# The second block's two layers by Strassen's method over pairs of token tiles

## Chip, cores and metric

One core of a Trainium2 chip runs the whole program. The metric is the device time of one execution in microseconds (us). Engines: PE (TensorE, matmuls), DVE (VectorE), ACT (ScalarE), POOL (GpSimd), and SP, which only starts transfers here.

## What is computed

Three stages on 4608 tokens of 512 features, all in fp32. Chunked attention (64 heads of 576 keys, chunks of 64) gives `x`; then two dense blocks follow, cut to this:

```python
x = attention(q, k, v)                                  # [4608, 512]
a = x @ w1;  b = x @ w2                                 # [4608, 1024] each
y = (a * b @ w3) @ w_out                                # first block,  [4608, 512]
h = y @ w_in                                            # second block, [4608, 2048]
g = np.maximum(h, 0) + alpha * np.minimum(h, 0)         # PReLU, alpha per feature
out = g @ w_out2                                        # [4608, 512]
```

## The kernel before

Features lie on the 128 partitions, tokens along them, in 9 tiles ("groups") of 512 tokens. An fp32 operand is split in a high part that TensorE takes as it is and a low rest: ACT copies the high part, DVE subtracts it from the whole. `product` (from L273) makes each block product of three matmuls, high x high (L276), low x high (L277), high x low (L280), each of 128 columns of weights by 512 tokens.

The first stage ("fold") multiplies `w3` by the first block's `w_out`. Then the first block runs group by group (`phase_a`): per step f of eight, 12 matmuls for a, 12 for b, DVE's product of both, and 12 that add into y; between them lies the attention of the next group: `scores` (L291), `transpose_probs` (L304), `attend` (L316) and DVE's softmax. y goes to device memory as `y_dram`. TensorE, ACT, DVE run `phase_a` as a loop of two groups per turn, the last group apart.

The second block (`phase_b`) again goes group by group, with both layers interleaved: per hidden block f of 16, `hidden(f)` makes 12 matmuls into one of four PSUM banks, DVE makes the PReLU from the bank in two instructions, L679 (min with 0, times alpha) and L681 (max with 0, plus the first), ACT copies the high part (L547), DVE subtracts (L576), and `output(f - 2)` makes 12 matmuls that add into four banks of 512 output features each for 128 tokens. ACT copies these out at the end of a group (L557) and stores them (L559). The hidden values never leave the chip. TensorE runs phase_b as a loop of two groups per turn too. The split weights of both layers (`wio`, 16 x 8 KiB a partition) stay in SBUF; ACT and DVE split them at the end of the first block and in the first group of the second.

The order of work is each engine's own program with counting semaphores written by hand: an engine waits in place, and what stands behind the wait in its program waits too. SP's transfers keep the order in which they are written.

Of the kernel before, what the change touches and what calls it, by code (L numbers as in the profile page):

```python
# [13 lines left out]
HI, LO = 0, 1  # L33


def attention_bilinear_prelu(
# [24 lines left out]
    STAGES = 4  # L61

    C1, C2, A0, B0 = 0, FA, 2 * FA, 3 * FA
    B_EARLY = 4

    def slot(r):
        return r % RAW_SLOTS if r < B0 else r % 2
# [7 lines left out]


# [4 lines left out]
    assert PAIRS == 4 and TOK == 512 and FA == 8 and FB == 16 and KX == 4 and NY == 4  # L81

    with ExitStack() as ctx:
# [5 lines left out]
        def sem(name):  # L89
# [3 lines left out]

# [8 lines left out]
        k_bd = [at(f"k_bd{i}", 176 + 4 * i, [CH, P]) for i in range(2)]  # L102
        shifted = at("shifted", 184, [CH, D])
        exps = at("exps", 186, [CH, D])
        probs = at("probs", 188, [TOK])
        probs_t = at("probs_t", 190, [CP, 2, P])
        raw = [at(f"raw{i}", o, [W]) for i, o in enumerate((196, 200, 144, 148))]

        wo = [at(f"wo{f}", 112 + 4 * f, [2, TOK], F32R) for f in range(FA)]
        w3t = [at(f"w3t{i}", 32 + 4 * i, [2, TOK], F32R) for i in range(W3T_SLOTS)]  # L110

        wio = [at(f"wio{f}", 164 + 8 * f if f < B_EARLY else 8 * (f - B_EARLY), [2, W], F32R)
               for f in range(FB)]
        y_hl = [at(f"y_hl{i}", 112 - 16 * i, [2, NY, TOK], F32R) for i in range(2)]
        y_in = at("y_in", 156, [NY, TOK])
        g_hl = [at(f"g_hl{i}", 128 + 4 * i, [2, TOK], F32R) for i in range(4)]
        o_sb = at("o_sb", 144, [TS, TOK])
        g_sb = [at(f"g_sb{i}", 152 + 2 * i, [TOK]) for i in range(2)]

        ident = at("ident", 204, [P])  # L120
        alpha_sb = at("alpha_sb", 204.5, [FB])
        row_max = at("row_max", 204.625, [CH])
        row_sum = at("row_sum", 204.75, [CH])
        row_den = at("row_den", 204.875, [CH])
        row_inv = at("row_inv", 205, [CH])

        bank = [ctx.enter_context(nc.psum_tensor(f"bank{i}", [P, TOK], F32)) for i in range(8)]
        BANK_A, BANK_B, BANK_S, BANK_T = 4, 5, 6, 7

# [37 lines left out]
        y_loaded = sem("y_loaded")  # L167
        y_hi_ready = sem("y_hi_ready")
        y_lo_ready = sem("y_lo_ready")
# [3 lines left out]
        g_hi_ready = sem("g_hi_ready")  # L173
        g_lo_ready = sem("g_lo_ready")
        out_ready = sem("out_ready")
        out_copied = sem("out_copied")
        out_stored = sem("out_stored")


        sp_turn = sem("sp_turn")  # L180
        pool_turn = sem("pool_turn")
# [3 lines left out]

        @block.sync
        def _(sp):
            def load_pair(g, hp):
                s = hp % STAGES
                n = PAIRS * g + hp  # L190
                if not (isinstance(n, int) and n < STAGES):

                    sp.wait_ge(heads_ready, n - STAGES + 1)
                    sp.sem_inc(sp_turn, 1)
                sp.dma_start(stage[s][:, :, :], qkv[g, hp]).then_inc(stage_loaded[s], 16)
# [8 lines left out]
            def load_y(g):  # L204
                if isinstance(g, int):
                    sp.wait_ge(y_stored, 16 * (g + 2))
                if not (isinstance(g, int) and g == 0):
                    sp.wait_ge(y_lo_ready, NY * g)
                    sp.sem_inc(sp_turn, 1)
                sp.dma_start(y_in[:, :, :], y_dram[g]).then_inc(y_loaded, 16)  # L210

            for f in range(FA):
                load_raw(C1 + f, w3t_wo[f], W)
                if f % 2:
                    load_pair(0, f // 2)
                if f == 0:
                    sp.dma_start(alpha_sb[:, :], alpha).then_inc(alpha_loaded, 16)
            for f in range(FA):
                load_raw(C2 + f, w3t_rest[f], TOK)
            for f in range(FA):  # L220
                load_raw(A0 + f, w_ab[f].rearrange("p a k c -> p (a k c)"), W)
                if f % 2:
                    load_pair(1, f // 2)
            with sp.Fori(1, GROUPS - 1) as t:
                for hp in range(PAIRS):
                    load_pair(t + 1, hp)

            sp.wait_ge(heads_ready, PAIRS * GROUPS)
            load_y(0)
            for f in range(FB):  # L230
                load_raw(B0 + f, w_in_out[f], W)
                if f == 4:
                    load_y(1)
            sp.wait_ge(y_stored, 16 * (GROUPS + 1))
            with sp.Fori(2, GROUPS) as t:
                load_y(t)


        @block.gpsimd
        def _(pool):  # L240
# [10 lines left out]
            def build(g, hp):  # L251
                s = hp % 2
                n = PAIRS * g + hp
                pool.wait_ge(stage_loaded[hp], 16 * (g + 1))
                if not (isinstance(n, int) and n < 2):
                    pool.wait_ge(scores_ready, n - 1)
                pool.sem_inc(pool_turn, 1)
                for h in range(2):
                    part = slice(D * h, D * h + D)
                    nc.gpsimd.tensor_copy(  # L260
                        k_bd[s][part, :, part],
                        stage[hp][part, 1, :].rearrange("p (c k) -> p c k", k=D),
                    ).then_inc(diag_built, 1)

            for hp in range(PAIRS):
                build(0, hp)
            with pool.Fori(0, GROUPS - 1) as t:
                for hp in range(PAIRS):
                    build(t + 1, hp)


        @block.tensor
        def _(pe):  # L273
            def product(dst, stat, mov, first, last, wait_lo=None):

                nc.tensor.matmul(dst, stat(HI), mov(HI), start=first, stop=False)  # L276
                nc.tensor.matmul(dst, stat(LO), mov(HI), start=False, stop=False)  # L277
                if wait_lo:
                    wait_lo()
                return nc.tensor.matmul(dst, stat(HI), mov(LO), start=False, stop=last)  # L280

            def scores(g, hp):

                n = PAIRS * g + hp
                pe.wait_ge(stage_loaded[hp], 16 * (g + 1))
                pe.wait_ge(diag_built, 2 * (n + 1))
                if not (isinstance(n, int) and n == 0):
                    pe.wait_ge(shifted_ready, n)
                for c in range(CH):
                    half = D * (c % 2)  # L290
                    mm = nc.tensor.matmul(bank[BANK_S][half:half + D, P * (c // 2):P * (c // 2) + P],  # L291
                                          stage[hp][:, 0, D * c:D * c + D], k_bd[hp % 2][:, c, :],
# [3 lines left out]
            def transpose_probs(g, hp):  # L296
                n = PAIRS * g + hp
                pe.wait_ge(ident_ready, 1)
                pe.wait_ge(probs_ready, n + 1)
                if not (isinstance(n, int) and n == 0):  # L300
                    pe.wait_ge(probs_t_ready, n)
                    pe.wait_ge(x_lo_ready, n)
                for j in range(CP):
                    mm = nc.tensor.transpose(bank[BANK_T][:, P * j:P * j + P], probs[:, P * j:P * j + P],  # L304
                                             ident[:, :])
                mm.then_inc(transposed, 1)

            def attend(g, hp):


                n = PAIRS * g + hp
                pe.wait_ge(probs_t_ready, n + 1)
                v = stage[hp][:, 2, :].rearrange("p (j h d) -> p j h d", h=2, d=D)
# [8 lines left out]
            for s in range(2 * FA):  # L322
# [3 lines left out]
                for i, b in enumerate(banks_of[half]):  # L326
                    if (s, i) in SCORES_AT:
                        scores(0, SCORES_AT.index((s, i)))
                    if (s, i) in TRANSPOSE_AT:
                        transpose_probs(0, TRANSPOSE_AT.index((s, i)))  # L330
                    if (s, i) in ATTEND_AT:
                        attend(0, ATTEND_AT.index((s, i)))
                    if half == 1 and f == 0 and i >= 2:
                        pe.wait_ge(w3o_lo_ready, b + 1)
                    mm = product(bank[b][:, :], lambda e: w3t[s % W3T_SLOTS][:, e, P * i:P * i + P],
# [5 lines left out]
            def phase_a(t, par, with_attention):  # L341
# [402 lines left out]
```

## Time and profile before

| | |
|---|---|
| median of 3 runs (lowest to highest) | 1547.98 us (1547.87 to 1548.39) |
| profiled execution | 1547.35 us, span 1545.5 us |
| granted TensorE clock, mean | 0.996 |
| matmuls | 7536 (an fp32 one counts twice) |
| fold, first block, second block from | 0, 65, 758 us |

The span is the time from the first to the last instruction. A matmul's end is modelled and overlaps the next, so its pace is read from the number in a stretch, not from the mean length. "Idle before" names what released the engine.

### The profile page before, as it was taken

What the parts mean: (1) busy time and instruction counts of PE and PEld (TensorE: products, weight loads), DVE (VectorE), ACT (ScalarE), POOL (GpSimd) and SP (SyncE); (2) the same over time, 40 slices, a digit from 0 to 9 for tenths busy, and PEclk for the clock granted to TensorE, in tenths of its full rate; (3) what the DMA queues carried; (4) which work ended last, traced back from release to release, by engine and by line L of the source; (5) the groups of instructions that cost most, each with busy time, mean ns of one, the idle gap of its engine ahead of it and who ended that gap; (6) DMA issues with size and microseconds to landing.
All of it is one profiled execution on the core that took longest, in us unless ns stands there. A gap on an engine that the chain in (4) does not pass through costs nothing.

```text
span 1545.5 us, 18721 instructions
## 1 busy us (share of the span) xinstructions
PE 1521.0 (98%) x7536; PEld 1248.1 (81%) x7536; DVE 598.2 (39%) x920; ACT 369.5 (24%) x669; POOL 48.9 (3%) x81
## 2 busy tenths in 40 slices
PE   7999989999999899999999999999999999999998
PEld 6788878887888788888888888888888888888887
DVE  5543323332333233333364443433434443433433
ACT  4433222322222222222222111111212111111211
POOL 2100000000000000000000000000000000000000
PEclk9999999999999999999999999999999999999999
DMA  6421111111111101011231000010101000010000
GB/s 231 157 89 69 42 70 42 69 41 70 42 65 45 70 21 61 28 55 50 101 109 69 1 28 27 0 54 0 54 0 54 0 27 27 0 54 0 28 0 28
DMA packets 18926, 76.44 MB, mean 49 GB/s; under 512 B 2224, under 2 KB 2224, under 8 KB 16560
## 3 DMA queue, kind: packets, MB, share of 16 engines
q1 hardware_dynamic: 12384, 56.64, 10.6%
q10 hardware_dynamic: 6480, 18.88, 3.1%
q8 instruction: 51, 0.84, 0.2%
q14 instruction: 11, 0.09, 0.0%
HBM read 56.63 MB, written 18.87 MB: 49 GB/s over the span
## 4 chain that ended last, share of the span: by engine, by line
PE 97%; issue 1%; DMA 1%; ACT 1%; DVE 0%; SPq 0%; ACTq 0%
PE bank L276 31%; PE bank L277 30%; PE bank L280 30%; PE bank L316 2%; PE bank L291 2%; PE bank L304 1%; DMA raw<-w3t_wo 1%; ACT probs_t L469 0%; DVE w3t L576 0%; DVE wo L576 0%; ACT o_sb L557 0%; SPq L202 0%; DVE probs L605 0%; DVE shifted L594 0%; DVE row_sum L597 0%
## 5 line engine op out<-in xcount | busy, mean ns | idle before, releaser
L679 DVE TENSOR_SCALAR g_sb<-bank,alpha_sb 128x512 f32<-128x512 f32 x144 | 108.2, 751 | 434.7 <-PE bank L280 434.7
L276 PE MATMUL bank<-x,wab 128*128 128x512 f32 x576 | 233.4, 405 | 12.0 <-issue 12.0
L547 ACT CAST g_hl<-g_sb 128x512 fp32r<-128x512 f32 x144 | 89.6, 622 | 593.4 <-DVE g_sb L681 593.4
L277 PE MATMUL bank<-x,wab 128*128 128x512 f32 x576 | 226.8, 394 | 0.0
L280 PE MATMUL bank<-x,wab 128*128 128x512 f32 x576 | 226.6, 393 | 0.0
L276 PE MATMUL bank<-wio,g_hl 128*128 128x512 f32 x576 | 224.1, 389 | 0.0
L280 PE MATMUL bank<-wio,g_hl 128*128 128x512 f32 x576 | 224.1, 389 | 0.0
L280 PE MATMUL bank<-y_hl,wio 128*128 128x512 f32 x576 | 224.1, 389 | 0.0
L277 PE MATMUL bank<-wio,g_hl 128*128 128x512 f32 x576 | 224.1, 389 | 0.0
L276 PE MATMUL bank<-y_hl,wio 128*128 128x512 f32 x576 | 224.1, 389 | 0.0
L277 PE MATMUL bank<-y_hl,wio 128*128 128x512 f32 x576 | 224.1, 389 | 0.0
L276 PEld LDWEIGHTS bank<-x,wab 128*128 128x128 f32 x576 | 109.4, 190 | 39.6 <-issue 18.6
L280 PEld LDWEIGHTS bank<-x,wab 128*128 128x128 f32 x576 | 109.4, 190 | 23.7
L277 PEld LDWEIGHTS bank<-wio,g_hl 128*128 128x128 f32 x576 | 108.2, 188 | 22.5
L280 PEld LDWEIGHTS bank<-y_hl,wio 128*128 128x128 f32 x576 | 108.2, 188 | 22.5
L276 PEld LDWEIGHTS bank<-wio,g_hl 128*128 128x128 f32 x576 | 108.1, 188 | 22.6
L276 PEld LDWEIGHTS bank<-y_hl,wio 128*128 128x128 f32 x576 | 108.2, 188 | 22.4
L277 PEld LDWEIGHTS bank<-x,wab 128*128 128x128 f32 x576 | 109.6, 190 | 20.6
L277 PEld LDWEIGHTS bank<-y_hl,wio 128*128 128x128 f32 x576 | 108.0, 188 | 22.4
L280 PEld LDWEIGHTS bank<-wio,g_hl 128*128 128x128 f32 x576 | 108.0, 188 | 22.3
L648 DVE TENSOR_TENSOR ab<-bank,a_sb 128x512 f32<-128x512 f32 x72 | 49.6, 688 | 188.6 <-PE bank L280 188.6
L276 PE MATMUL bank<-ab_hl,w3o 128*128 128x512 f32 x288 | 113.0, 392 | 0.0
(56 smaller groups left out, 1478.7 us busy)
## 6 DMA issues: line engine op xcount, KB each, us to landing
stage<-qkv SPq DMA_DIRECT2D x36, 768.0 KB, 4.5
y_dram<-y_out ACTq DMA_DIRECT2D x9, 1024.0 KB, 3.9
y_in<-y_dram SPq DMA_DIRECT2D x9, 1024.0 KB, 4.8
out<-o_sb ACTq DMA_DIRECT2D x36, 256.0 KB, 2.0
raw<-w_in_out SPq DMA_DIRECT2D x16, 512.0 KB, 3.3
raw<-w3t_wo SPq DMA_DIRECT2D x8, 512.0 KB, 6.3
raw<-w_ab SPq DMA_DIRECT2D x8, 512.0 KB, 3.5
raw<-w3t_rest SPq DMA_DIRECT2D x8, 256.0 KB, 2.7
```

Source lines behind the costliest of these rows:

```text
L276: nc.tensor.matmul(dst, stat(HI), mov(HI), start=first, stop=False)
L277: nc.tensor.matmul(dst, stat(LO), mov(HI), start=False, stop=False)
L280: return nc.tensor.matmul(dst, stat(HI), mov(LO), start=False, stop=last)
L291: mm = nc.tensor.matmul(bank[BANK_S][half:half + D, P * (c // 2):P * (c // 2) + P], stage[hp][:, 0, D * c:D * c + D], k_bd[hp % 2][:, c, : ...
L304: mm = nc.tensor.transpose(bank[BANK_T][:, P * j:P * j + P], probs[:, P * j:P * j + P], ident[:, :])
L316: mm = nc.tensor.matmul(bank[BANK_T][D * h:D * h + D, P * j:P * j + P], v[:, j, h, :], probs_t[:, j, h, :], start=True, stop=True)
L547: nc.scalar.copy(g_hl[f % 4][:, HI, :], g_sb[f % 2][:, :]).then_inc(g_hi_ready, 1)
L648: nc.vector.tensor_tensor(ab[f % 2][:, :], bank[BANK_B][:, :], a_sb[f % 2][:, :], ALU.mult).then_inc(b_free, 1)
L679: nc.vector.tensor_scalar(g, h, 0.0, alpha_sb[:, f:f + 1], ALU.min, ALU.mult).then_inc(neg_ready, 1)
```

## The change

The second block's tiles are taken in four pairs, tile 8 alone. Per pair a layer's left operand (tokens x features) and its weights are cut in 2 x 2 blocks and multiplied by the Strassen-Winograd form: seven block products instead of eight, and sums of blocks before and after. The layers run apart: all of layer 1 (four pairs, then tile 8 in the old way), with g and the sums that layer 2 wants written to device memory (`g_dram`, five blocks per pair and feature block; `g_alone`), then all of layer 2, which reads them back.

Sums of weights are made during the first block, groups 1 to 6: SP loads four blocks, POOL makes four sums (`sum_blocks`), ACT and DVE split them in two pieces, SP stores them; 16 times. SBUF then holds all weights of one layer (`r3`, later `r4`). All loops are unrolled, in every engine; the attention has three staging slots instead of four and one softmax tile instead of three.

*Layer 1.* A round (`gi`, 32 of them) is one pair p and one feature block f of eight: products 1, 4, 5, 6, 2, 3, 7, each two block products, 42 matmuls in all, on four PSUM banks, the other four in the next round. Products 6, 3, 7 and 2 add onto banks; so ACT copies products 1, 4, 5 and the bank after 6 to SBUF (`copy_c`, into a ring `c_t` of seven slots). DVE adds the banks to the copies (`combine`) and makes the PReLU in place (`prelu`). POOL makes two sums of the results (`sum_g`), SP stores five blocks per round. In the last round of a pair ACT and DVE split the next pair's seven left operands (`l_hi`, `l_lo`), whose sums POOL makes (S1 and S3 early, S2 and S4 in that round).

*Layer 2.* A pair takes 28 chunks of 12 matmuls. ACT and DVE split each chunk's left operand into a ring of four (`lo_hi`, `lo_lo`), four chunks ahead, from b16 (2 MB) and blocks of 1 MB streamed through two slots; POOL makes S2 and S4 in b16 from the streams. The result has features on partitions, so TensorE transposes it in four fp32 pieces per 128 tokens (`transpose_out`), and ACT copies and stores it (`copy_out`).

The core of the diff (of `Fori` loops and waits only what is spoken of):

```diff
+ORDER = (1, 4, 5, 6, 2, 3, 7)
-    STAGES = 4
+    STAGES = 3
+    CRING = 7
...
         @block.gpsimd
+            def sum_g(gi):
+                pool.wait_ge(g_ready, 4 * gi + 4)
...
+                c1, c4, c5 = (c_t[(4 * gi + k) % CRING] for k in range(3))
+                nc.gpsimd.tensor_tensor(s1_g[:, :], c4[:, :], c5[:, :], ALU.add).then_inc(g_sum_ready, 1)
+                pool.wait_ge(g_sum_ready, 2 * gi + 1)
+                nc.gpsimd.tensor_tensor(c4[:, :], c1[:, :], c4[:, :], ALU.subtract).then_inc(g_sum_ready, 1)
...
         @block.tensor
-            with pe.Fori(0, GROUPS - 1, 2) as t:
-                phase_a(t, 0, True)
-                phase_a(t + 1, 1, True)
-            phase_a(GROUPS - 1, 0, False)
+            for t in range(GROUPS):
+                phase_a(t)
...
+                    dst = {1: X, 4: WW, 5: Y, 6: X, 2: Z, 3: Y, 7: X}
...
+                        pe.wait_ge(h_ready, 4 * (gi - 1))
+                    for j, pr in enumerate(ORDER):
+                        if f == 0:
+                            pe.wait_ge(l_hi_ready, NP * p + j + 1)
+                            pe.wait_ge(l_lo_ready, NP * p + j + 1)
+                        if pr in (6, 3, 7):
+                            pe.wait_ge(c_ready, 4 * gi + {6: 1, 3: 3, 7: 4}[pr])
+                        for k in range(2):
+                            mm = product(bank[dst[pr]], lambda e: r3[f][:, pr - 1, e, P * k:P * k + P],
+                                         lambda e: lt[j][:, e, k, :], k == 0 and pr in OPENS, k == 1, more=pr not in OPENS)
+                        mm.then_inc(prod_done, 1)
...
+        COPY_BANK = {1: (0, 0), 4: (1, 3), 5: (2, 1), 6: (3, 0)}
...
         @block.scalar
+            def copy_c(gi, pr):
+                k, b = COPY_BANK[pr]
+                n = 4 * gi + k
+                act.wait_ge(prod_done, NP * gi + ORDER.index(pr) + 1)
+                old = n - CRING
+                if old >= 0:
+                    act.wait_ge(c_stored[n % CRING], 16 * (n // CRING))
+                    if old % 4 == 0:
+                        act.wait_ge(g_sum_ready, 2 * (old // 4) + 2)
...
+                nc.scalar.copy(c_t[n % CRING][:, :], bank[bb + b]).then_inc(c_ready, 1)
...
+            for gi in range(1, FH * TPAIRS):
+                p, f = divmod(gi, FH)
+                for j, pr in enumerate(ORDER):
+                    if pr in COPY_BANK:
+                        copy_c(gi, pr)
+                    if f == FH - 1:
+                        if p < TPAIRS - 1:
+                            l_hi(p + 1, j)
...
         @block.vector
+            def prelu(u, c, src, f):
...
+                nc.vector.tensor_scalar(neg[:, :], src, 0.0, alpha_sb[:, f:f + 1], ALU.min,
+                                        ALU.mult).then_inc(neg_ready, 1)
+                dve.wait_ge(neg_ready, u + 1)
+                nc.vector.scalar_tensor_tensor(out=c, in0=src, scalar=0.0, in1=neg[:, :], op0=ALU.max,
+                                               op1=ALU.add).then_inc(g_ready, 1)
...
+                for j in range(4):
+                    refill_lo(j)
+                combine(gi, 0, 1, 2, ALU.add, 5, 1)
+                act_on(0, 0, f)
+                refill_lo(4)
+                combine(gi, 3, 6, 1, ALU.add, 6, 4)
+                act_on(1, 3, f + FH)
+                refill_lo(5)
+                combine(gi, 1, 4, 0, ALU.subtract, 7, 4)
+                combine(gi, 2, 5, 0, ALU.add, 7, 4)
+                refill_lo(6)
+                act_on(2, 1, f)
+                act_on(3, 2, f + FH)
```

## Rows read from the trace of the kernel before

**Rows 1.** The page's table of busy time by engine, whole span.

```profile
PE 1521.0 (98%) x7536; PEld 1248.1 (81%) x7536; DVE 598.2 (39%) x920; ACT 369.5 (24%) x669; POOL 48.9 (3%) x81
```

**Rows 2.** Busy us by stretch: its length, PE, PEld, DVE, ACT, POOL; second block.

```profile
757.86:1545.50 787.64, 783.60 (x3457) 648.46 (x3455) 328.58 (x476) 140.80 (x228) 0.00 (x0) 1.00 0.08 30
```

**Rows 3.** The chain of waits in order of time: start, length, what.

```profile
75.38 0.44 PE bank L304 x4
...
211.37 1.02 PE bank L316 x16
...
218.05 3.94 issue
...
292.94 1.02 PE bank L316 x16
...
368.98 1.02 PE bank L316 x16
...
375.67 3.68 issue
...
451.72 1.02 PE bank L316 x16
...
527.76 1.02 PE bank L316 x16
...
534.45 4.36 issue
...
610.01 1.02 PE bank L316 x16
```

**Rows 4.** Groups of instructions by line and shape: busy, mean ns of one, idle before.

```profile
L679 DVE TENSOR_SCALAR g_sb<-bank,alpha_sb 128x512 f32<-128x512 f32 x144 | 108.2, 751 | 434.7 <-PE bank L280 434.7
L681 DVE SCALAR_TENSOR_TENSOR g_sb<-bank,g_sb 128x512 f32<-128x512 f32 x144 | 99.6, 692 | 5.0
L576 DVE TENSOR_TENSOR g_hl<-g_sb,g_hl 128x512 fp32r<-128x512 f32 x144 | 98.3, 683 | 0.8
...
L648 DVE TENSOR_TENSOR ab<-bank,a_sb 128x512 f32<-128x512 f32 x72 | 49.6, 688 | 188.6 <-PE bank L280 188.6
L260 POOL COPY k_bd<-stage 64x512 f32<-64x512 f32 x72 | 45.6, 633 | 588.4 <-PE bank L291 519.9 <-DMA stage<-qkv 66.3
...
L576 DVE TENSOR_TENSOR wio<-raw,wio 128x1024 fp32r<-128x1024 f32 x16 | 19.6, 1225 | 13.5 <-ACT wio L455 13.5
...
L455 ACT CAST wio<-raw 128x1024 fp32r<-128x1024 f32 x16 | 16.7, 1044 | 0.0
```

**Rows 5.** Instructions in order of time: POOL at the start, then a step of the first block.

```profile
0.28 0.10 POOL L737 MEMSET const-float32-1.0<- 128x1 f32 x1
...
3.85 0.29 POOL L246 TENSOR_SCALAR_AFFINE_SELECT ident<-ident 128x128 f32<-128x128 f32 x1 [0.24 <-POOL ident L244]
...
752.19 0.39 PE L280 MATMUL bank<-x,wab 128*128 128x512 f32 x1
...
752.69 0.69 DVE L648 TENSOR_TENSOR ab<-bank,a_sb 128x512 f32<-128x512 f32 x1 [4.61 <-PE bank L280]
```

**Rows 6.** Instructions in order of time: POOL and DVE together, in the fold, and POOL alone.

```profile
18.71 1.95 POOL L260 COPY k_bd<-stage 64x512 f32<-64x512 f32 x2 [2.88 <-DMA stage<-qkv]
19.09 1.10 DVE L576 TENSOR_TENSOR wo<-raw,wo 128x512 fp32r<-128x512 f32 x1
...
27.54 1.28 POOL L260 COPY k_bd<-stage 64x512 f32<-64x512 f32 x2 [6.88 <-PE bank L291]
```

**Rows 7.** Transfers in the first 60 us, GB/s in 40 slices of 1.5 us.

```profile
GB/s 0 232 265 232 366 411 418 423 425 416 429 392 427 381 247 179 16 131 188 30 0 0 175 0 78 97 0 191 158 0 0 117 243 30 322 421 341 115 0 8
```

**Rows 8.** Instructions in order of time, the end: last matmul, copies and stores.

```profile
1541.07 0.39 PE L280 MATMUL bank<-wio,g_hl 128*128 128x512 f32 x1
...
1542.50 0.58 ACT L557 COPY o_sb<-bank 128x512 f32<-128x512 f32 x1 [0.41 <-ACT o_sb L557]
1543.12 0.34 ACTq L559 DMA_DIRECT2D out<-o_sb  x1
```

More of the change, by code:

```diff
@@ L117, in attention_bilinear_prelu @@
[L117 to L127, printed above, removed]
[L128 removed]
+        r3 = [at(f"r3_{f}", 14 * f, [NP, 2, CB], F32R) for f in range(FH)]
@@ new lines, in attention_bilinear_prelu, with c_stores, block_after @@
+        out_stored = [sem(f"out_stored{i}") for i in range(TS)]
+        def c_stores(i, before):
+            return sum(n % CRING == i for n in range(before))
+        def block_after(m):
+            p, r = divmod(m, PCH)
+            if p < TPAIRS and r >= PCH - TS:
+                return TS * 2 * p + r - (PCH - TS)
+            if p > 0 and 1 <= r <= TS and (p < TPAIRS or r <= TS):
+                return TS * (2 * p - 1) + r - 1
+            return None
+        OPENS = (1, 4, 5, 2)
+        FILLS = PCH * TPAIRS + ACH
@@ L230, in _ @@
[L230 to L236, printed above, removed]
+                if f in (1, 3, 5):
+                    load_pair(4 + f // 2)
+            for t in range(GROUPS - 1):
+                for f in range(FA):
+                    n = {2: 3, 4: 4, 6: 5, 7: 6}.get(f, HEADS) + PAIRS * (t + 1)
+                    if n < HEADS:
+                        load_pair(n)
+                    q, r = prep_step(t, f)
+                    if r == 0:
+                        load_blocks(q)
+                    elif r is not None:
+                        store_piece(q, r - 1)
@@ L272, in _, with product @@
+            for p in range(TPAIRS):
+                for which in range(2):
+                    for e in range(CCH):
+                        sum_b16(p, e, which)
         @block.tensor
         def _(pe):
-            def product(dst, stat, mov, first, last, wait_lo=None):
-                nc.tensor.matmul(dst, stat(HI), mov(HI), start=first, stop=False)
-                nc.tensor.matmul(dst, stat(LO), mov(HI), start=False, stop=False)
+            def product(dst, stat, mov, first, last, wait_lo=None, more=False):
+                nc.tensor.matmul(dst, stat(HI), mov(HI), start=first, stop=False, skip_group_check=more)
+                nc.tensor.matmul(dst, stat(LO), mov(HI), start=False, stop=False, skip_group_check=more)
@@ L278, in product, with scores @@
                 if wait_lo:
                     wait_lo()
[L280 to L285, printed above, removed]
+                return nc.tensor.matmul(dst, stat(HI), mov(LO), start=False, stop=last, skip_group_check=more)
+            def scores(n):
+                s = n % STAGES
+                pe.wait_ge(stage_loaded[s], 16 * (n // STAGES + 1))
@@ L428, in parts @@
+            for b in range(TS):
+                transpose_out(TS * ALONE + b)
         def parts(r):
@@ new lines, in copy_out @@
+            def copy_out(tb):
+                tile, b = divmod(tb, TS)
+                act.wait_ge(t_ready, tb + 1)
+                if tile:
+                    act.wait_ge(out_stored[b], 16 * tile)
+                nc.scalar.copy(o_sb[b][:, :], bank[6 + tb % 2]).then_inc(t_copied, 1)
+                act.wait_ge(t_copied, tb + 1)
+                act.dma_start(out[TOK * tile + P * b:TOK * tile + P * b + P, :], o_sb[b][:, :],
+                              ).then_inc(out_stored[b], 16)
+            for m in range(FILLS + 4):
+                if m >= 4:
+                    p, r = divmod(m - 4, PCH)
+                    if p < TPAIRS and COPY_AFTER.get(r) in (1, 4, 5, 6):
+                        copy_co(p, COPY_AFTER[r])
+                    if block_after(m - 4) is not None:
+                        copy_out(block_after(m - 4))
+                if m < FILLS:
+                    lo_hi(m)
@@ L570, in _ @@
+            act.wait_ge(chunk_done, FILLS)
+            act.wait_ge(t_ready, TS * 2 * TPAIRS - TS)
+            nc.scalar.copy(c_o[0][:, :, :], bank2[2][:, :, :]).then_inc(o8_ready, 1)
+            for b in range(TS):
+                copy_out(TS * ALONE + b)
+            for i in range(TS):
+                act.wait_ge(out_stored[i], 16 * GROUPS)
         @block.vector
```

874 lines of the change are left out of this document (636 added, 238 removed).

## The prediction

> **What bounds the kernel now.** The busy table comes first: TensorE (PE) is busy 98% of the span, the next engine, VectorE (DVE), 39% [rows 1]. The second block alone is read from the windows view: 757.86 to 1545.5, 3456 matmuls by the loops (the window counts 3457), one every 783.60 / 3457 = 0.2267 us without a hole, while DVE is busy 329 of 788 us and ScalarE (ACT) 141 [rows 2]. So time there is the number of matmuls times 0.2267, and the other engines hold large reserves. In the first block the chain of waits shows the only holes: three "issue" pieces of 3.94, 3.68 and 4.36 us, each at the jump back of the two-group loop [rows 3]. From one group's last attention product to the next takes 76.04 us without a jump (292.94 to 368.98) and 81.57, 82.74 and 82.25 with one: 5.5, 6.7 and 6.2 us, more than the holes, because TensorE's clock is at its lower level for some matmuls behind each.
>
> **The change, part by part.** The sum goes against the profiled execution's own 1547.35 us (span 1545.5 and 1.85 around it); the median of the runs, 1547.98, lies 0.63 above.
>
> *Loops gone:* every engine's code is straight now. The last group of each block was straight before and had no hole. −18.4 us.
>
> *Fewer matmuls:* per pair of tiles a layer takes 7 x 48 = 336 matmuls for 384; four pairs and two layers save 8 x 48 = 384. 384 x 0.2267 = −87.0 us.
>
> *Transposes of the output:* 36 blocks of four, at 0.44 us as on the chain [rows 3]: +15.8 us. Sum so far 1457.7.
>
> *First block, costed at nothing:* 32 weight pieces (ACT 1.04, DVE 1.23 us each [rows 4]) replace 16 equal splits that lay in the second block; GpSimd (POOL) gets 64 block sums, SP 48 loads, 32 stores. Their cover is a step of TensorE of some 9 us (76.04 / 8), in which DVE and ACT work under 4 us. SP runs in order: a store that waits for its split holds the next head load, which is asked for two pairs ahead (19 us). If that cover fails, scores wait, at most some microseconds in a group.
>
> *Layer 1, one round* (42 matmuls, 9.52 us, products 1, 4, 5, 6, 2, 3, 7; a "prelu" is DVE's two instructions). Here the reserves end, because of one ring: the copy of product 6 writes the slot that POOL's second sum of the round before still reads (seven slots, four per round), and TensorE's product 7 waits for that copy. The chain from copy to copy: DVE's add for product 6, prelu, two adds, two prelus; two POOL sums; the ACT copy. Prices [rows 4, 5]: an add reads PSUM and SBUF, 0.69; prelu 0.75 + 0.69; some 0.03 between dependent instructions (5.0 us of idle before 144 of them), so 0.72 and 1.50; a POOL sum has no row. Its bounds are one copy of 64x512 (0.63) and twice that; I take the fixed 0.10 of a one-column memset and twice the remaining 0.53, for two tensors are read: 1.16, near the upper end as the read seems to set the copy's pace. 0.24 between dependent POOL instructions; the ACT copy 0.59 [rows 8]; some 0.2 us of signals. Chain: 3 x 0.72 + 3 x 1.50 + 2 x 1.16 + 1.03 = 10.01 us. DVE closes a second loop: copy (to product 7's start 0.1), products 7, 1, 4, 5, 6, 2 (8.16), 0.27 from the last matmul to a reader [rows 5], the add for product 1 and a prelu (2.22): 10.75. The start of the add for product 6 follows the later of the two, and the two alternate, so the round settles at their mean, 10.38 us, 0.86 above TensorE's 9.52. 31 rounds wait so: +26.7.
>
> *Refill of the left operands,* in the last round of pairs 0 to 2. ACT's and DVE's seven splits of 1024 columns (1.04, 1.23) stand in order among the copies and prelus, and two POOL sums of 1024 (0.10 + 2.12 = 2.22) among the splits. By the clock of that round on TensorE: DVE is through with the round before at 5.6, POOL with its sums at 8.2 and with S2 at 10.6; splits 0 to 2 end at 9.4, split 3 waits for S2 and ends at 13.0; add, prelu, split 4 at 16.5; POOL's S4 18.9; split 5 at 21.3 (add and prelu lie before it); two adds, split 6, two prelus 27.0; POOL 29.7; the copy 30.4. The copy of the refill round was at 8.9: 21.5 us for 10.38, so 11.1 each, +33.4 for three. TensorE stands still for 5 to 7 us twice in it, first because the next round's first copy is queued on ACT behind split 6. Behind such holes it runs at the lower clock [rows 3]: product 7 costs 1.36 more, +4.1 for three.
>
> *The port that POOL and DVE share.* Two POOL copies that take 1.28 alone took 1.95 beside a DVE subtraction of two SBUF tensors, and that one 1.10 instead of 0.69 [rows 6]. Some five such meetings per pair (splits with S2, S4 and the early sums) at 0.41: +6.
>
> *Seams.* First block to layer 1: copies and y copies stand in line on ACT, +0.7. To layer 2: the first product waits for the last prelu, 0.27 + 1.5: +1.8. During tile 8's layer 1, seven loads of 2.1 MB, stores and a stream block (19 MB) go out in 33 us. At the 420 GB/s that the loads reached at the start [rows 7] they need 45 us, and the stream block lands about when ACT wants it, 58 us after layer 1: +1; at 350 GB/s it would be +7, at best nothing. Layer 2 itself: 10 MB per pair in 80 us, 28 splits on ACT and DVE (29 and 34 of 80 us) three chunks ahead: nothing; the cover is the ring of four chunks, 8 us. Tail: from the last matmul to the end 4.2 us now [rows 8]; later a copy of two banks (1.3), signals and transposes (0.8), then four copies and stores at 1.0 us each as now: 8.4, so +4.2.
>
> Sum: 1457.7 + 26.7 + 33.4 + 4.1 + 6 + 7.7 = **1536 us**, 0.8% faster: of the 105 us that loops and matmuls give, 94 come back (16 for transposes), the rest nearly all in layer 1.
>
> **Bounds.** POOL sum at 0.63: the loops are 8.95 and 10.75, the round 9.85; refills lose some 2 us each: 1513. At 1.27: 1540. The prelu's two instructions read SBUF only, which no row shows; they could lie at half of the time per column or at double, and these are the rivals.
>
> **Rivals.**
> (1) *DVE gets through SBUF faster.* 512 columns take 0.54 us on DVE (1.225 − 0.683 [rows 4]). If the first instruction of the prelu needs half of that, 0.27 less, the loops are 9.20 and 10.48, the round 9.84: +10 instead of +27; refills 31, the shared port 8: 1518. Against it: no DVE row runs at more than one column per cycle; the two-SBUF subtraction (0.683) is no faster than the PSUM ones [rows 4]. The Trainium skill's page "VectorE: DVE Perf Modes", section "The perf-mode tier table", gives fp32 tensor_scalar twice the rate when source and destination lie in SBUF; this case's trace can't show it, since its only wide tensor_scalar reads PSUM.
> (2) *The other side: DVE's second prelu instruction slows down.* It reads two SBUF tensors now, one PSUM and one SBUF before. At 0.54 more (every column twice) a prelu is 2.04 and the chain, 11.63, sets the round: +65, in sum 1574; with the first instruction faster as in (1), round 10.92, +43: 1553. It decides from about 0.2 us more, where the sum passes the time of before. Against it: the subtraction with two SBUF inputs keeps its pace, 0.683 [rows 4]. For it: this operation was never seen with them. The Trainium skill's page "Vector Engine (DVE) Microarchitecture Reference", section "Points that are easy to get wrong", states that this form "with two non-bf16 SBUF sources halves throughput"; no run here shows it, and the row of the other two-source form speaks against reading it broadly.
> (3) *The loop gaps stay in another form.* If straight code of some 14,600 TensorE instructions stalls in loading, the 18 us don't come: 1553. The straight stretches of before speak against it.
>
> **Chances.** Forecast 0.32 (alone 1518 to 1550: POOL's price and the refills); (1) 0.30; (2) 0.26; (3) 0.05; 0.07 that the chain is shorter than I count (to 1505). About 0.2%, 3 us, is what can be told from no change here. Below 1545: (1), the short chain, most of the forecast, a little of (2): 0.62. Within: 0.08. Above: (2), (3), the forecast's upper end: 0.30. The range leaves out the slow end of (2) and the lowest tenth: 1504 to 1565.
>
> **What would show it.** TensorE: 7296 matmuls, no issue gaps, 76.0 us per group throughout. Layer 1 rounds of 10.4 us in which product 7 waits for ACT's copy, and that copy for POOL; three refills of about 21 us; DVE rows of 0.75 and 0.69 at the prelu's lines, POOL sums of 1.16 and 2.22. Layer 2 without a hole. It is wrong if rounds run at 9.5 (no chain), if a prelu instruction is off by 0.3, if layer 2 waits for its streams, or if the first block's groups grow.

## The result and the profile after

| | before | after |
|---|---|---|
| median | 1548.39 us (1547.87 to 1549.54, 5 runs) | 1540.68 us (1539.11 to 1541.28, 5 runs) |
| profiled execution: own time, span | 1547.35, 1545.5 | 1539.11, 1537.3 |

The ratio is 0.9947, 95% interval 0.9933 to 0.9962: 0.5% faster. The prediction was 1536. That looks as if the sum had been right; its parts were not, as the stretches show.

First, the page: the table of busy time, and three groups (busy, mean ns, idle time before and its releaser).

```profile
PE 1469.3 (96%) x7296; PEld 1196.7 (78%) x7296; DVE 847.7 (55%) x1051; ACT 519.1 (34%) x800; POOL 330.4 (21%) x257
...
L580 PE MATMUL bank<-lt,r 128*128 128x512 f32 x496 | 200.9, 405 | 46.8 <-ACT c_t L961 46.2
L580 PE MATMUL bank<-x,wab 128*128 128x512 f32 x576 | 230.8, 401 | 0.0
...
L580 PE MATMUL bank<-lo_t,r 128*128 128x512 f32 x496 | 197.9, 399 | 7.4 <-DVE lo_t L1050 7.4
```

Against [rows 1] TensorE does 240 instructions less (384 matmuls fewer, 144 transposes more) and stands at 96%. The first block (x, wab) never waits: the jumps are gone, and layer 1 begins at 740.00 instead of 757.86. Layer 1 (lt) waits 46.8 us, nearly all for ScalarE's copy into the ring; layer 2 (lo_t) 7.4.

The windows view has layer 1 of the pairs, layer 1 of tile 8, layer 2 and the tail (columns as in [rows 2]):

```profile
740.00:1110.30 370.30, 323.46 (x1345) 259.16 (x1344) 285.96 (x403) 99.30 (x157) 118.67 (x75) 0.95 0.41 152
1110.30:1153.90 43.60, 43.60 (x194) 35.89 (x192) 25.79 (x37) 2.00 (x2) 2.58 (x2) 1.00 0.96 376
1153.90:1528.90 375.00, 367.61 (x1665) 303.09 (x1664) 222.67 (x138) 156.54 (x166) 98.24 (x32) 0.99 0.46 164
1528.90:1537.30 8.40, 2.48 (x17) 1.69 (x16) 1.22 (x1) 3.35 (x5) 0.00 (x0) 0.87 0.33 126
```

1344 matmuls at 0.2267 would be 304.7 us; layer 1 of the pairs took 370.4, 65.7 more. Ordinary products (1536 of them) would have been 348.2. So this layer saves 192 matmuls and is 22 us slower for it. Where the 65.7 us lie is seen round by round: the distance of the first matmuls of two rounds, 9.52 where nothing waits.

```
round      0      1      2      3      4      5      6      7   (us; after)
pair 0   9.52  17.41   9.90   9.54  10.19   9.52  14.31  10.74
pair 1  21.17   9.54   9.90   9.54  10.75   9.52  14.05  10.82
pair 2  21.18   9.52   9.90   9.54   9.86   9.56  13.77  11.06
pair 3  19.96   9.54   9.90   9.54   9.86   9.57   9.84  11.35
```

Three patterns: one long round 1 (+7.9), three refills (round 0 of pairs 1 to 3, with round 7 ahead of them, +37.8), three long rounds 6 (+13.6); all others together +6.5. The holes on TensorE's timeline belong to round 1 of pair 0, to the first refill (both), and to the seam to layer 2 (two):

```profile
759.30 0.79 PE L580 MATMUL bank<-lt,r 128*128 128x512 f32 x1 [5.53 <-ACT c_t L961]
...
842.78 0.77 PE L580 MATMUL bank<-lt,r 128*128 128x512 f32 x1 [7.40 <-ACT c_t L961]
...
850.84 0.47 PE L580 MATMUL bank<-lt,r 128*128 128x512 f32 x1 [2.37 <-ACT c_t L961]
...
1156.86 0.77 PE L580 MATMUL bank<-lo_t,r 128*128 128x512 f32 x1 [2.79 <-DVE lo_t L1050]
...
1179.38 0.77 PE L580 MATMUL bank<-lo_t,r 128*128 128x512 f32 x1 [4.60 <-DVE lo_t L1050]
```

Behind most of them a matmul of 0.39 us takes 0.77. TensorE then runs at the lower of its two clock levels, 1.2 GHz for 2.4, and the windows view (columns as above) gives the granted clock in its eighth place, first for the hole of round 1, then for the stretch behind it:

```profile
753.80:759.30 5.50, 0.00 (x1) 0.00 (x1) 0.69 (x1) 0.64 (x2) 0.58 (x1) 0.78 0.98 401
759.30:763.30 4.00, 4.00 (x9) 3.13 (x10) 0.00 (x0) 1.51 (x3) 1.96 (x2) 0.50 0.38 142
```

Matmuls start every 0.43 us there (nine in 4 us) instead of every 0.23; that is why a hole of 5.5 us costs 7.9. In the kernel before it was the same behind a jump (0.50 from 379.30 to 383.50).

The prices, from the views of two lines (ns, minimum, median, maximum) and of the groups by shape:

```profile
L1157 DVE TENSOR_SCALAR neg<-c_t,alpha_sb x128: 475/486/2221, 747.8 to 1113.4; 128x512 f32<-128x512 f32 x128
L1157 DVE TENSOR_SCALAR neg<-bank,alpha_sb x16: 750/751/752, 1114.8 to 1154.1; 128x512 f32<-128x512 f32 x16
...
L1160 DVE SCALAR_TENSOR_TENSOR c_t<-c_t,neg x128: 691/693/2776, 748.3 to 1113.9; 128x512 f32<-128x512 f32 x128
L1160 DVE SCALAR_TENSOR_TENSOR c_t<-bank,neg x16: 691/692/692, 1115.6 to 1154.9; 128x512 f32<-128x512 f32 x16
...
L544 POOL TENSOR_TENSOR s_g<-c_t,c_t 128x512 f32<-128x512 f32 x32 | 44.0, 1374 | 236.8 <-DVE c_t L1160 219.0 <-DMA y_dram<-y_out 17.8
...
L522 POOL TENSOR_TENSOR ysrc<-ysrc,ysrc 128x1024 f32<-128x1024 f32 x4 | 9.8, 2445 | 0.3
```

The prelu's first instruction takes 0.486 from SBUF and 0.751 from PSUM, in one kernel; its second takes the same from either. The maxima are found beside GpSimd's sums: in round 6 VectorE's two stand beside the early sums of the next pair (timeline of VectorE, then of GpSimd).

```profile
804.29 1.89 DVE L1157 TENSOR_SCALAR neg<-c_t,alpha_sb 128x512 f32<-128x512 f32 x1
806.21 2.78 DVE L1160 SCALAR_TENSOR_TENSOR c_t<-c_t,neg 128x512 f32<-128x512 f32 x1
...
803.50 2.40 POOL L519 TENSOR_TENSOR s_y<-ysrc 128x1024 f32<-128x1024 f32 x1
805.97 2.47 POOL L522 TENSOR_TENSOR ysrc<-ysrc,ysrc 128x1024 f32<-128x1024 f32 x1
```

VectorE's first ends at 806.18 where GpSimd's S1 ends at 805.90, the second at 808.99 where S3 ends at 808.44: the prelu has cost 3.5 us more than 1.18.

### The profile page after: what moved, and what is told of

Read it like the earlier page. It is cut to its first block, busy times and chain, and to the rows that moved or that the text cites. A ratio compares the mean times of both kernels' runs of the same rounds, so it can differ in the third digit from the quotient of the medians.

```text
span 1537.3 us, 18455 instructions
## 1 busy us (share of the span) xinstructions
PE 1469.3 (96%) x7296; PEld 1196.7 (78%) x7296; DVE 847.7 (55%) x1051; ACT 519.1 (34%) x800; POOL 330.4 (21%) x257
## 4 chain that ended last, share of the span: by engine, by line
PE 80%; DVE 6%; issue 4%; POOL 4%; DMA 4%; ACT 2%; ACTq 0%; DVEq 0%; SPq 0%; POOLq 0%
PE bank L580 25%; PE bank L584 24%; PE bank L581 24%; PE bank L615 2%; PE bank L594 2%; DVE neg L1157 2%; DVE c_t L1152 2%; DVE c_t L1160 2%; POOL s_g L544 2%; POOL c_t L546 2%; DMA strm<-g_dram 1%; DMA g_dram<-c_t 1%; PE bank L606 1%; PE bank L761 1%; DMA y_dram<-y_out 1%
## 5 line engine op out<-in xcount | busy, mean ns | idle before, releaser
L580 PE MATMUL bank<-lt,r 128*128 128x512 f32 x496 | 200.9, 405 | 46.8 <-ACT c_t L961 46.2
L580 PE MATMUL bank<-lo_t,r 128*128 128x512 f32 x496 | 197.9, 399 | 7.4 <-DVE lo_t L1050 7.4
L584 PE MATMUL bank<-lt,r 128*128 128x512 f32 x496 | 197.8, 399 | 0.0
L581 PE MATMUL bank<-lt,r 128*128 128x512 f32 x496 | 197.6, 398 | 0.0
L584 PE MATMUL bank<-lo_t,r 128*128 128x512 f32 x496 | 194.7, 393 | 0.0
L581 PE MATMUL bank<-lo_t,r 128*128 128x512 f32 x496 | 194.4, 392 | 0.0
L1050 DVE TENSOR_TENSOR lo_t<-strm,lo_t 128x1024 fp32r<-128x1024 f32 x72 | 135.9, 1910 | 90.5 <-ACT lo_t L1005 90.5
L961 ACT COPY c_t<-bank 128x512 f32<-128x512 f32 x128 | 74.3, 588 | 242.8 <-PE bank L584 135.1
L580 PEld LDWEIGHTS bank<-lt,r 128*128 128x128 f32 x496 | 96.2, 194 | 76.2 <-ACT c_t L961 27.2
L569 POOL TENSOR_TENSOR b<-strm,b 128x1024 f32<-128x1024 f32 x32 | 98.2, 3095 | 234.7 <-DMA strm<-g_dram 222.4
L484 POOL COPY k_bd<-stage 64x512 f32<-64x512 f32 x72 | 50.9, 707 | 428.7 <-DMA stage<-qkv 344.0
L1152 DVE TENSOR_TENSOR c_t<-bank,c_t 128x512 f32<-128x512 f32 x128 | 85.0, 685 | 64.3 <-PE bank L584 62.6
L580 PEld LDWEIGHTS bank<-lo_t,r 128*128 128x128 f32 x496 | 94.1, 190 | 27.0 <-issue 8.4
L580 PE MATMUL bank<-ab_hl,w3o 128*128 128x512 f32 x288 | 113.0, 392 | 0.0
L581 PE MATMUL bank<-ab_hl,w3o 128*128 128x512 f32 x288 | 112.1, 389 | 0.0
```

Of the source, the lines that this page charges most:

```text
L484: nc.gpsimd.tensor_copy(k_bd[n % 2][part, :, part], stage[s][part, 1, :].rearrange("p (c k) -> p c k", k=D),).then_inc(diag_built, 1)
L569: nc.gpsimd.tensor_tensor(part, strm[q % 2][:, 2 * (e % 2):2 * (e % 2) + 2, :], part, ALU.subtract).then_inc(b16_sum_ready, 1)
L961: nc.scalar.copy(c_t[n % CRING][:, :], bank[bb + b]).then_inc(c_ready, 1)
L1050: return nc.vector.tensor_tensor(dst, whole, hi.bitcast(F32), ALU.subtract)
L1152: nc.vector.tensor_tensor(c, bank[bb + b], c, op).then_inc(h_ready, 1)
```

## The experiments

The theory after this reading: beside the transposes, the removed matmuls are given back at five places, each with its own cause: the ring, the refills, GpSimd's early sums, the store of y of tile 8, and the seam to layer 2. The main rival is one common cause, VectorE's load, which would hide any single cure. Medians are of 4 or 5 runs unless said. Ratios are against the kernel before, measured beside each (1547.3 to 1548.5 us); gains are against 1540.68, so they are good to some 2 us only.

**e1, the jumps alone** (kernel before):

```diff
-            with pe.Fori(0, GROUPS - 1, 2) as t:
+            for t in range(0, GROUPS - 1, 2):
```

> The kernel of before with TensorE's two-group loop alone written out; the other engines keep their loops, the second block stays as it was. Theory (the three holes of 3.7 to 4.4 us and the low clock behind them belong to TensorE's own jump back): each of three groups falls from 81.6 to 82.7 to 76.0 us, about -18 in all, time near 1530, below the changed kernel's 1540.7; so the changed kernel's two layers by seven products would be about 10 us dearer than ordinary products. Rival (the other engines' jumps hold TensorE up as well): part of the gap stays in the waits for VectorE and ScalarE, and the time lies between 1535 and 1545.

1528.83 us, ratio 0.9876 (0.9860 to 0.9892). Not one "issue" wait is left in TensorE's list, granted clock 1.0. The theory holds: the 19 us (18.9 between the two spans) are TensorE's own jumps, and the changed kernel's faster time comes wholly from its loops being written out; the seven products cost 11.9 us net in this first version.

**e2, the ring:**

```diff
-                nc.gpsimd.tensor_tensor(s1_g[:, :], c4[:, :], c5[:, :], ALU.add).then_inc(g_sum_ready, 1)
+                nc.gpsimd.tensor_tensor(s1_g[:, :], c1[:, :], c4[:, :], ALU.subtract).then_inc(g_sum_ready, 1)
...
-                nc.gpsimd.tensor_tensor(c4[:, :], c1[:, :], c4[:, :], ALU.subtract).then_inc(g_sum_ready, 1)
+                nc.gpsimd.tensor_tensor(c4[:, :], c4[:, :], c5[:, :], ALU.add).then_inc(g_sum_ready, 1)
```

The two stores and the copies' waits for the two sums change places with them.

> The changed kernel with GpSimd's two sums of a round in the other order, so that the slot the copy of product 6 waits for is free one sum (1.3 to 1.4 us) earlier. Theory (the ring of seven slots makes the long rounds of 9.86 to 10.75 us): ordinary rounds come down to 9.52, about -4 us over layer 1, and each refill gives back 1.3: -8 in all, near 1532.5. Rival (VectorE's own load sets these rounds and the refills): under 2 us.

1533.40 us, ratio 0.9907 (0.9890 to 0.9923): -7.3. The size is as expected, the places are not. Rounds 2 fall from 9.90 to 9.52: these were bound by the ring, as the prediction's chain had it. Rounds 4, which come behind the 2 MB load for the next pair, rose (9.9 to 10.8 before, 10.1 to 11.5 now). Most came from rounds 6 (14.3, 14.1, 13.8 to 12.4, 11.9, 13.3) and rounds 7 (44.0 to 39.8 in all four); the refills gave nothing (21.2, 21.2, 20.0 to 20.6, 22.0, 20.7), against an expectation of 1.3 each. Layer 1 of the pairs is 8.6 us shorter; pair 0 of layer 2 gave 2.8 of it back (86.3 to 89.1).

**e3, GpSimd's early sums left out:**

```diff
-                        sum_y_early(p + 1)
+                        pool.wait_ge(ysrc_loaded, 32 * (p + 2))
+                        pool.sem_inc(y_sum_ready, 2)
```

> The changed kernel without GpSimd's first two sums of 1024 columns (S1 and S3) for pairs 1 to 3; their loads stay. It leaves out that part of the left operands. Theory (VectorE's instructions wait while GpSimd holds the port they share): round 6 of pairs 0 to 2 falls from 13.8 to 14.3 us to 10 or less, -13 in all, near 1528; rows of the prelu's two lines over 1.2 us go. Rival (stores held up behind the 2 MB load of the next pair, which stays here): the rounds keep over 12 us, less than 4 us gained.

1529.23 us, ratio 0.9881 (0.9864 to 0.9897): -11.5. Rounds 6: 9.62, 9.90, 9.90. The load that stayed costs nothing there; GpSimd's sums did.

**e4, the loads ahead of the y store:** loads 4 to 7 move into rounds 0, 1, 3 and 4.

```diff
-            for f, b in ((0, 2), (1, 4), (2, 6), (3, 7), (4, 8), (5, 8), (7, 8)):
+            for f, b in ((0, 2), (1, 4), (2, 6), (3, 7)):
...
+                    if gi == 0:
+                        sp.wait_ge(b_ready, FA * ALONE + 8)
+                        load_r3(4)
...
```

> The changed kernel with the last four right-operand loads of layer 1 (1.8 MB each) issued in rounds 0, 1, 3 and 4 instead of ahead of round 0. Theory (the store of y of tile 8 queues behind them, 12.6 us, and the copies into the slots that it reads wait for it): the store takes under 6 us, round 1 falls from 17.4 us to about 10, -7 us, near 1533.5. Rival (the loads only move: stores of rounds 1 to 4 now wait behind them): round 1 gains, and rounds 2 to 5 give back more than half.

1533.25 us, ratio 0.9899 (0.9883 to 0.9916): -7.4. Round 1 falls from 17.41 to 9.95, and the landing of tile 8's y store from 12.6 us to 4.5. In the changed kernel ScalarE's copies into the ring had waited for that store (its timeline):

```profile
758.66 1.56 ACT L961 COPY c_t<-bank 128x512 f32<-128x512 f32 x3 [11.72 <-DMA y_dram<-y_out]
```

Rounds 2 to 5 of pair 0 take 39.9 against 39.2: nearly nothing goes back.

**e5 and e9, the early sums in pieces under VectorE's adds:**

```diff
-                    if f == 4 and p < TPAIRS - 1:
-                        sum_y_early(p + 1)
+                    if 3 <= f <= 6 and p < TPAIRS - 1:
+                        pool.wait_ge(g_ready, 4 * (FH * p + f) + 2)
+                        early_piece(p + 1, f - 3)   # 512 columns, ahead of sum_g
```

> The changed kernel with the first two sums of 1024 columns for the next pair cut into four of 512, one in each of rounds 3 to 6, and released when the second prelu of the round is done, so that they lie beside VectorE's two adds, which read a PSUM bank. Theory (only VectorE's instructions whose operands all lie in SBUF are held up by GpSimd): a piece of about 1.3 us beside 1.44 us of adds costs nearly nothing, round 6 falls from 14 to under 10.5 us, -10 to -13 in all. Rival (the adds are held up just as much): each piece costs its whole length, 12 x 1.3 = 15.6, and nothing is gained.

1546.47 us (11 runs), ratio 0.9998 (0.9989 to 1.0007): 5.8 *slower* than the changed kernel, outside both expectations. The long rounds 6 are gone (9.97), but rounds 4 take 15.5, 15.9 and 15.3. GpSimd's timeline tells why:

```profile
792.47 1.27 POOL L532 TENSOR_TENSOR s_y<-ysrc 128x512 f32<-128x512 f32 x1 [9.91 <-DMA ysrc<-y_dram]
793.70 1.44 POOL L557 TENSOR_TENSOR s_g<-c_t,c_t 128x512 f32<-128x512 f32 x1
```

The first piece waited for its load, and the ring's sums were queued behind the waiting piece. e9 issues that load one round earlier (`if f == 1` for `if f == 2`):

> Run e5 with the load of the next pair's y issued after round 1 instead of round 2. In e5 GpSimd's first piece waited 9.91 us for that load in round 3 and held the round's sums behind it. Theory (the pieces themselves are free, the wait ahead of the sums was the cost): round 4 falls from 15.3 to 15.9 us to about 10, the other rounds stay as in e5, so the gain over the changed kernel is 10 to 13 us, near 1529. Rival (the pieces collide with VectorE after all): less than 5 us gained.

1530.92 us, ratio 0.9889 (0.9874 to 0.9904): -9.8, at the lower edge of the theory. Rounds 4 are at 9.52 to 9.68, rounds 6 at 9.55, 9.68 and 9.52. Some goes back: round 3, which now follows the load, rose in pairs 0 and 2 (11.38, 10.82), and rounds 7 of pairs 0 to 2 from 10.7 to 11.1 to 11.6 to 11.7. The adds are not held up by a piece that lies beside them (e9, VectorE and GpSimd in order of time):

```profile
807.63 1.28 DVE L1166 TENSOR_TENSOR c_t<-bank,c_t 128x512 f32<-128x512 f32 x2
808.83 0.55 DVE L1171 TENSOR_SCALAR neg<-c_t,alpha_sb 128x512 f32<-128x512 f32 x1
...
807.79 1.30 POOL L534 TENSOR_TENSOR ysrc<-ysrc,ysrc 128x512 f32<-128x512 f32 x1 [3.15 <-DVE c_t L1174]
```

**e6, the seam to layer 2:** the second stream block is loaded ahead of the last three r4 loads; VectorE's first two splits stand ahead of tile 8's last four prelus; the first products wait for the prelus of their own banks.

```diff
...
+                if u in (12, 13):
+                    lo_lo(u - 12)
...
-                            pe.wait_ge(g_ready, 4 * FH * TPAIRS + FB)
+                            pe.wait_ge(g_ready, 4 * FH * TPAIRS + FB - 6)
```

> The changed kernel with the seam to layer 2 reordered: the second stream block is loaded ahead of the last three right-operand loads, VectorE's first two splits stand ahead of the last four prelus, and TensorE's first product waits for the prelus of its own banks only. Theory (both holes, 2.79 and 4.60 us, are places in a queue): both go, and the lower clock behind them, pair 0 of layer 2 falls from 86.3 to about 80.5 us, -8 to -9 in all. Rival (the transfers are limited by the rate of the DMA engines, 376 GB/s at 0.96 busy): the second hole moves to the late right operands and under 4 us are gained.

1530.24 us, ratio 0.9895 (0.9880 to 0.9910): -10.4. Both holes are gone, and pair 0 of layer 2 takes 78.29 us for 86.34. The DMA engines moved 416 GB/s there (1150 to 1170) without a stall of TensorE: it was the order of the work, not the rate. The run doesn't part its three edits.

**e7, the order of work in the refills** (ScalarE's split 6 ahead of split 5 and two copies ahead of that; VectorE's last splits between the prelus):

```diff
...
-                refill_lo(6)
+                if refill:
+                    act_on(1, 3, f + FH)
+                refill_lo(5)
                 act_on(2, 1, f)
                 act_on(3, 2, f + FH)
+                refill_lo(6)
```

> The changed kernel with another order of work in the refill rounds: ScalarE splits operand 6 ahead of operand 5 and copies the next round's first two products before operand 5; VectorE's last splits stand behind the adds and between the prelus. The number of instructions is the same. Theory (the refill's loss is the queue order, with VectorE's 8.6 us of splits as the floor): the round behind a refill falls from 21.2 to 16 or 17 us, -4 to -5 each, -12 to -15 in all. Rival (the chain through the ring and the two sums of the left operands binds whatever the order): under 4 us in all.

1540.47 us (5 runs), ratio 0.9956 (0.9943 to 0.9970): nothing, as the rival has it. Refill and the round behind it together: 29.4, 30.7, 29.2 for 30.7, 30.7, 29.5. The order did matter to VectorE: in the changed kernel it stood idle in each refill ahead of its fourth split (first refill below), and in e7 that gap is gone. TensorE gained next to nothing by it, and why stays open.

```profile
833.38 1.23 DVE L1050 TENSOR_TENSOR lt<-ysrc,lt 128x1024 fp32r<-128x1024 f32 x1 [3.41 <-ACT lt L890]
```

**e8 and e10, all of it:** e2, e4, e5, e6 and e7 together (e8), then with the earlier load of e9 (e10).

> The changed kernel with the edits of the runs e2, e4, e5, e6 and e7 together. If the causes are separate places on TensorE's path the gains add: -8 -7 -11 -8 -13 = -47, near 1494. Rival (they share one chain, the ring and VectorE's load, so that one gain takes another's): half of it, near 1515.

> Run e8 with the same earlier load. Round 4 of pairs 0 to 2 falls from 12.7, 14.35 and 14.53 us to about 9.6 to 10: -12 us, near 1501. If the earlier load only puts the stores of round 2 behind it, round 3 gives back half: near 1507.

e8 1513.48 us, ratio 0.9784 (0.9770 to 0.9797); e10 **1504.22 us**, ratio 0.9722 (0.9709 to 0.9736). e8 alone would have spoken for its rival; but it held e5, which by itself gained nothing: rounds 4 still took 12.7, 14.4 and 14.5 us in it. In e10, with the earlier load, they are at 9.52 to 9.54; its time lies between its two expectations. The single gains, with e9 for e5 (7.3 + 7.4 + 9.8 + 10.4 + 0.2 = 35.1), come near to what e10 gains, 36.5; taken from the ratios it is 29 and 35. So no common cause takes one gain from another on the whole. The places aren't wholly apart, though: rounds 6 lose 4.9 us in e2, 13.3 in e9 and 12.9 in e10, where both edits stand. e10 beats the changed kernel, and e1 by 24.6. What is left are the refills, 18.5, 20.0 and 20.0 us. In the first of them VectorE works with no gap over 0.15 us (its timeline in e10, cut; a row can hold several instructions):

```profile
813.76 3.45 DVE L1079 TENSOR_TENSOR lt<-ysrc,lt 128x1024 fp32r<-128x1024 f32 x2
817.14 2.31 DVE L1079 TENSOR_TENSOR lt<-s_y,lt 128x1024 fp32r<-128x1024 f32 x1
819.37 0.68 DVE L1181 TENSOR_TENSOR c_t<-bank,c_t 128x512 f32<-128x512 f32 x1
820.09 1.91 DVE L1186 TENSOR_SCALAR neg<-c_t,alpha_sb 128x512 f32<-128x512 f32 x1
822.03 0.69 DVE L1189 SCALAR_TENSOR_TENSOR c_t<-c_t,neg 128x512 f32<-128x512 f32 x1
822.87 2.36 DVE L1079 TENSOR_TENSOR lt<-ysrc,lt 128x1024 fp32r<-128x1024 f32 x2
...
832.50 1.22 DVE L1079 TENSOR_TENSOR lt<-ysrc,lt 128x1024 fp32r<-128x1024 f32 x1
```

Some of it is being held up: 2.31 for 1.23, 1.91 for 0.49, 3.45 for 2.46. Is it those, or VectorE's own work?

**e11, S2 and S4 of the refills on VectorE** (base e10):

```diff
...
-                        sum_y_s2(p + 1)
-                        sum_y_s4(p + 1)
...
+                left_sum(1, 2, ysrc[0][:, 0:2, :], s1_y[:, :, :])    # DVE, behind split 1
...
+                left_sum(5, 3, ysrc[0][:, 2:4, :], ysrc[0][:, 2:4, :])   # DVE, behind the add for product 6
```

> Run e10 with the last two sums of the left operands (S2 and S4) of pairs 1 to 3 on VectorE instead of GpSimd. Theory (the refill is bound by VectorE, which in e8 works without a gap from 816.4 to 836.3, and some 4 us of that is time in which its instructions are held up by GpSimd's sums): two sums of 1.23 on VectorE for 4 us of hold-up and a wait of about 2 for S2: the long round falls from 19.9 to about 17.5, -5 to -8 in all against e10, near 1495. Rival (VectorE's number of instructions alone is the bound): +2.5 each, near 1508.

1504.56 us, ratio 0.9723 (0.9710 to 0.9736): the same as e10. The long round falls by 0.3 only. In a refill and the round behind it VectorE's instructions are held up by 3.7 us instead of 5.7 (what each took over the shortest of its kind), and the two sums add 2.4 us of its own work: what the hold-up cost, the sums cost. Both expectations missed; they lie on either side of it.

**e12, half of VectorE's work in the refills' splits left out** (base e10; the other 512 columns keep their old low halves):

```diff
-                subtract(lt[j][:, LO, :, :], l_source(p, j)[0], lt[j][:, HI, :, :])
+                k = 1 if p else 2
+                subtract(lt[j][:, LO, 0:k, :], l_source(p, j)[0][:, 0:k, :], lt[j][:, HI, 0:k, :])
```

> Run e10 with VectorE's splits in the three refills cut to the first 512 of 1024 columns; it leaves out the low halves of the other columns of the left operands of pairs 1 to 3. Theory (the refill is bound by VectorE's number of columns, since its rows show no gap in it): 7 x 0.54 = 3.8 us less work per refill, and the long round falls by as much or more from 18.5 to 20.0, in all -11 to -14, near 1492. Rival (GpSimd's sums or ScalarE's queue set the refill, and VectorE is full only because it is held up): under 1.5 each, near 1501.

1492.33 us, ratio 0.9641 (0.9628 to 0.9654): -11.9 against e10, 4.0 per refill on average for 3.8 us of work taken out (refill and the round behind it: 1.5, 5.9 and 4.5 less). GpSimd's part can be set apart, because the hold-ups stayed (VectorE in the first refill of e12, against the e10 rows above):

```profile
812.50 2.39 DVE L1079 TENSOR_TENSOR lt<-ysrc,lt 128x512 fp32r<-128x512 f32 x2
814.81 1.77 DVE L1079 TENSOR_TENSOR lt<-s_y,lt 128x512 fp32r<-128x512 f32 x1
816.51 0.68 DVE L1182 TENSOR_TENSOR c_t<-bank,c_t 128x512 f32<-128x512 f32 x1
817.23 1.90 DVE L1187 TENSOR_SCALAR neg<-c_t,alpha_sb 128x512 f32<-128x512 f32 x1
```

A split of 0.69 takes 1.77 here, 1.1 more, as 2.31 for 1.23 is in e10; the prelu's first instruction takes 1.90, as there. So in e10 VectorE's own columns are the bound of a refill. For the changed kernel that isn't shown: its VectorE still had the idle 3.41 us.

## Why the prediction was right in sign and size, and where its steps failed

Term by term, predicted and measured, against the profiled 1539.1:

| step | predicted | measured |
|---|---|---|
| loops gone | -18.4 | -17.9 (e1 alone: -18.9) |
| fewer matmuls | -87.0 | -87.0: 0.2267 each kept wherever nothing waits |
| transposes | +15.8 | +15.8 is what layer 2 without its holes (364.0, with pair 0 as in e6) takes over its 1536 matmuls (348.2); the 32 of 36 blocks ahead of the tail are 14.3 of it, 0.45 each |
| ordinary rounds of layer 1 | +26.7 | +6.5 |
| refills with their clock | +37.5 | +37.8 |
| shared port | +6 | +13.6 |
| seam to layer 1 | +0.7 | +7.9 |
| seam to layer 2 | +2.8 | +11.0 |
| tail | 8.4 long | 8.4 long |

- **The first block at nothing** held: group after group takes 76.04 us, with 32 more pieces split in it.
- **The ring** was the right chain (e2) with a wrong price: "prelu 0.75 + 0.69". Rival (1) was right about the instruction: 0.486. With it the working of the prediction gives 9.84, and with the POOL sums at their measured 1.29 (1.16 forecast) some 9.97; measured, rounds of the 22 that the row counts lie mostly at 9.52 to 9.9, with rounds 4 up to 10.75. This is the term that was mis-sized, by 20 us. Part of that is the count: the forecast spreads 0.86 over 31 rounds, and on these 22 it is 19, so 12 too much; the other rounds are in the rows of the refills, the port and the seam. The Trainium skill's page "VectorE: DVE Perf Modes", section "The perf-mode tier table", gives twice the rate there; the rows agree, 0.265 us less where rival (1) had 0.27. Rival (1) had the right price here, but its 1518 has the port and the seams as much too cheap as the forecast.
- **Rival (2)** is refuted: 0.693 from two SBUF tensors, 0.692 with a PSUM one. The sentence of "Vector Engine (DVE) Microarchitecture Reference", section "Points that are easy to get wrong", of the Trainium skill, by which this form "halves throughput", doesn't show here.
- **The refills** come out to 0.3 us in the table, but from different bases: the forecast counts from rounds of 10.38, the measurement from 9.52. From 9.52 it has 42.7 for the six rounds, 4.9 too much. Inside, errors cancel: the holes of the first refill were 7.40 and 2.37 where 5 to 7 were expected twice, prelus were cheaper by 0.27, and GpSimd's sums held VectorE up by 5.1 to 6.8 us in a refill and the round behind it, which the forecast has under the port at 0.41 a meeting. The waits by VectorE in order were the right picture (split 3 does wait, 3.41 us of idle time); that without these waits VectorE's columns are the bound is what e12 adds.
- **The port** failed in its step "some five such meetings per pair at 0.41". That price came from a copy and a subtraction that overlapped for a moment [rows 6]. Without the early sums (e3) the long rounds 6 are gone. An instruction of VectorE that comes behind a running sum of 1024 columns ends only 0.3 to 0.6 us after that sum, 1.4 and 2.1 us late, and this lies on the ring's chain. The Trainium skill's page "SBUF — State Buffer", section "SBUF: two separate sides", says it: the port is locked for a whole instruction, against VectorE in a fast mode or with two SBUF inputs. The rows agree, and the adds beside a piece in e9 (PSUM and SBUF, 1.28 for two) show the free side of it.
- **The seams** failed in the step "copies and y copies stand in line on ACT, +0.7" and "the stream block lands about when ACT wants it, +1". In both a transfer that TensorE needs stood behind loads of some 2 MB each that nobody needed yet (the y store landed after 12.6 us, the stream block after 20.5), and at the second also a split behind prelus; the lengths of the queues were counted, the order in them wasn't. e4 and e6 took back 7.4 and 10.4 of these 7.9 and 11.0 us.
- **Rival (3)** is out: no gap in the straight code.

So 20 us too much in one term and 23 too little in three others: the number was near by luck, because errors cancelled, and its chance of 0.62 for faster rested on terms that were right only in sum. Two of the signs by which the prediction would call itself wrong did come: many rounds run at 9.5, and layer 2 waits for a stream (4.60 us). Where the expected 87 us went: 16 to transposes, 66 to layer 1 (its seam included), 11 to the seam to layer 2 and 4 to the tail, 97 in all; the 18 of the loops leave the gain of 8.

## What to carry to other kernels

Fewer matmuls are worth their time only where the other engines keep up stage by stage: here layer 1 gave back more than its 44 us until its queues were mended place by place, and the gain of the first version was the written-out loop's alone; undo each part by itself before crediting the idea. A wait is a cost to everything queued behind it (e5), so a load has to be issued before its first reader can come, and an urgent transfer before loads that can wait. Put GpSimd's sums beside VectorE instructions that read PSUM.

## What the runs showed of the hardware that was not expected

- VectorE's tensor_scalar over 512 fp32 columns: 0.486 us from SBUF, 0.751 from PSUM; scalar_tensor_tensor 0.69 from either.
- GpSimd's sum of two SBUF tensors: about 1.29 us for 512 columns, 2.35 to 2.47 for 1024, and up to 3.41 beside VectorE's splits; the prelu's two instructions, which read SBUF only, took up to 2.22 and 2.78 us beside it, for 0.49 and 0.69, and two adds from PSUM 1.28 as ever (e9).
- The 1 MB store of y took 12.6 us behind four loads of 1.8 MB issued ahead of it, and 4.5 with these issued later (e4); the median of the nine such stores is 3.9.
